# Attention, mixture of experts and a rational layer on one core: earlier casts, an earlier load of coefficients, other PSUM banks at two seams and fewer identity matmuls

## The chip, the core and the metric

The kernel runs on one core of one Trainium2 chip as a single program. The metric is the device time of one execution in microseconds (us). The program uses five instruction streams: TensorE (PE in the profile, with PEld for its weight loads), VectorE (DVE), ScalarE (ACT), GpSimd (POOL) and SyncE (SP), which issues most DMAs. Engines wait for one another through semaphores; a wait holds up everything behind it on the same engine.

## What is computed

Three stages follow one another (the reference, cut to what matters; `q`, `k`, `v` are 2 x 8 heads x 768 x 64):

```python
# 1 attention with 4 sink columns and a window of 128 back
scores = np.where(is_sink | in_window, scale * q @ k.T, -1e9)
a = np.exp(scores - scores.max(-1, keepdims=True)); a /= a.sum(-1, keepdims=True) + 1e-9
x = a @ v                              # as 1536 rows of 512
# 2 mixture of experts, top 1 of 8, for rows with x @ w_skip > 0 (about half)
y = gate * (np.maximum(x @ w1[e], 0) @ w2[e]); x = x + y
# 3 rational layer, d_ff = 2048
h = x @ w_in
g = (a0 + a1*h + a2*h*h + a3*h*h*h) / (1 + |b0|*|h| + |b1|*h*h + 1e-6)
out = g @ w_out
```

## The kernel before

Many operands are kept as two parts, a high part (a cast to the matmul type) and a low part (the original less the high part), so that products can be summed from parts. "Cast" and "subtract" below are these two operations. The program is a row of blocks, one for each stage (attention, routing, experts, rational), and a block begins only when all engines have ended the one before.

**Attention** works in 24 steps: 2 batches x 2 groups of 4 heads x 6 query tiles of 128. q and k of a group come in three thirds of 256 tokens; SP loads them in order (L150 to L170), and a third of the next group is loaded once the low part of the same third has been taken (L156, L160). In group 0 the parts are made by hand-written code: VectorE casts the first third of q (L409) and subtracts the first third of k and q (L411, L415), ScalarE casts the three thirds of k and the second and third of q (L385 to L397), and GpSimd subtracts all later thirds in order, k before q (L221 to L233). TensorE's loop (L323) runs for step j: `fill(j)`, `transpose(j-2)`, `score(j)` with the sinks' scores of step j+1, `weigh(j-3)`. A fill is a matmul of identity by identity whose result nobody reads; `WARM_UP` (L58) are run ahead of the first score, and `FILL` (L59) says how many stand before which steps. VectorE runs `softmax(j-1)`, `place_sinks(j)`, `normalise(j-4)` and now and then a cast of k for the next group (`high_k`, L463) in one in-order list; ScalarE runs `evacuate(j-2)`, `exponentials(j-1)` and casts of q. `weigh` accumulates into `sums_ps`, which lies in the bank `out_ps` (L92), and so waits until the step before has been normalised (L310).

**Experts** treat the active rows in tiles of 128 per expert; how many tiles there are is known only at run time, at most 19. GpSimd gathers the rows of a tile four tiles ahead and scatters the results; it tests each of the 19 numbers against the count twice (L1041, L1051), and ends by waiting for all scatters (L1069).

**Rational** treats the 1536 rows in 3 rounds of 4 tiles, and each round in 16 chunks of 128 columns of h. For chunk c of round m, TensorE's loop (L1328) runs `inner(c+3)` (12 matmuls into a bank of h), at c = 1, 4, 7, 10 four transposes for a tile of the next round (`turn`, L1089), and `outer(c)` (12 matmuls of g with w_out). There are three banks of h, so `inner(n)` waits until chunk n-3 has its g (L1290). One more bank, `t_ps` (L1123), takes the transposes. For each chunk ScalarE squares h, takes |b0 h|, starts denominator and numerator and later casts g; GpSimd adds the denominator (L1247), multiplies the numerator (L1249) and subtracts for the low part of g (L1240); VectorE takes the reciprocal (L1441) and two fused steps (L1443, L1446). In the first round ScalarE and GpSimd also split the last 12 rows of blocks of w_out (L1356, L1253). The six coefficients are loaded by SP at the start of the block, behind the first four tiles (L1197); ScalarE and VectorE wait for them before their first instruction (L1420, L1451).

```python
for c in range(C):                          # TensorE, L1329
    if c + LAG < C:
        inner(m, c + LAG)
    elif not last:
        inner(m + 1, c + LAG - C)
    for i in range(MT):
        if not last and c == turn(i):
            transpose(m + 1, i)
    outer(m, c, first)
```

## Time and profile before

| | us |
|---|---|
| median of 3 runs (583.17 to 583.65) | 583.53 |
| the profiled execution | 582.55 |
| its span, first to last instruction | 580.7 |
| TensorE busy | 548.1 (94%) |
| VectorE busy | 396.6 (68%) |
| ScalarE busy | 315.5 (54%) |
| GpSimd busy | 277.8 (48%) |

Attention fills the span to about 126 us, routing to about 160, the experts to about 292 and the rational layer the rest. The profile shows one execution; times in it run from the span's start. A row of the timeline gives start, duration, engine, line, operation, output and inputs, and how many equal instructions were merged; in square brackets stands how long the engine was idle before and what ended that. A matmul of 32-bit operands by the identity counts as two instructions, so that 4 fills are 8 instructions.

### The profile page before, as it was taken

Reading aid. Unit: us, or ns where it says so; the run is one execution under the profiler, and the core shown is the slowest. Engines: PE = TensorE matmul, PEld = TensorE weight load, DVE = VectorE, ACT = ScalarE, POOL = GpSimd, SP = SyncE. Lnnn points to the kernel's source line nnn. Section 1 sums busy time; section 2 is a strip of 40 time slices with the busy share of each in tenths; the row PEclk is TensorE's granted clock in tenths of the full one; section 3 lists DMA queues with packets and bytes.
Section 4 is the critical chain, followed back from the end, with each engine's and each line's share of the span. In section 5 each row is a group of like instructions: output and inputs, shape, how many; then the busy total and the mean of one; then the engine's idle time right before and its main releaser. Section 6 shows DMA issues by size and latency. Waiting matters only on the chain. (4 is left out here: it accounts for less than half of the span.)

```text
span 580.7 us, 9136 instructions
## 1 busy us (share of the span) xinstructions
PE 548.1 (94%) x3200; PEld 477.9 (82%) x3201; DVE 396.6 (68%) x426; ACT 315.5 (54%) x557; POOL 277.8 (48%) x233
## 2 busy tenths in 40 slices
PE   6999999989679999999678999999999999999997
PEld 6998999879679999999576888888888888888885
DVE  5668786613715445666517988988889888888883
ACT  4778776716004334546217776656655565755653
POOL 7756453000121111101007988976666767667663
PEclk9899999989779999999988999999999999999999
DMA  8945380039727679998240211100100000100002
GB/s 274 323 166 155 120 265 11 2 118 388 290 66 235 221 249 395 396 395 323 80 145 20 72 56 53 55 1 27 65 19 0 1 1 1 72 1 0 1 1 73
DMA packets 41256, 74.60 MB, mean 128 GB/s; under 512 B 15727, under 2 KB 15727, under 8 KB 41216
## 3 DMA queue, kind: packets, MB, share of 16 engines
q1 hardware_dynamic: 38048, 65.11, 31.7%
q10 hardware_dynamic: 1728, 5.24, 2.9%
q0 software_dynamic: 1440, 3.73, 2.0%
q8 instruction: 24, 0.39, 0.3%
q14 instruction: 16, 0.13, 0.1%
HBM read 63.26 MB, written 11.80 MB: 129 GB/s over the span
## 5 line engine op out<-in xcount | busy, mean ns | idle before, releaser
L1441 DVE RECIPROCAL den<-den 128x512 f32<-128x512 f32 x48 | 160.9, 3352 | 35.1 <-POOL den L1247 35.1
L1298 PE MATMUL moe_h_ps<-x_hi,work 128*128 128x512 f32 x384 | 97.1, 395 | 3.9 <-DVE g L1446 2.7
L1247 POOL TENSOR_TENSOR den<-den,side 128x512 f32<-128x512 f32 x48 | 62.2, 1296 | 79.1 <-ACT den L1371 79.1
L1298 PEld LDWEIGHTS moe_h_ps<-x_hi,work 128*128 128x128 f32 x384 | 72.7, 190 | 20.8 <-DVE g L1446 3.2
L912 PEld LDWEIGHTS h_ps<-x_tok,w_sb 128*128 128x128 f32 x576 | 67.0, 195 | 2.3 <-issue 1.7
L912 PE MATMUL h_ps<-x_tok,w_sb 128*128 128x128 f32 x576 | 67.3, 279 | 1.4 <-ACT x_tok L939 1.4
L1365 ACT ACTIVATE square<-moe_h_ps 128x512 f32<-128x512 f32 x48 | 28.6, 595 | 65.1 <-PE moe_h_ps L1298 65.1
L1240 POOL TENSOR_TENSOR g_lo<-g,g_hi 128x512 fp32r<-128x512 f32 x48 | 62.1, 1294 | 3.3 <-ACT g_hi L1393 3.3
L1249 POOL TENSOR_TENSOR g<-g,square 128x512 f32<-128x512 f32 x48 | 62.0, 1291 | 2.6 <-ACT g L1376 2.6
L1317 PE MATMUL o_ps<-w_out_hi,g_hi 128*128 128x512 f32 x144 | 57.6, 400 | 0.4 <-ACT g_hi L1393 0.4
L1318 PE MATMUL o_ps<-w_out_lo,g_hi 128*128 128x512 f32 x144 | 57.0, 396 | 0.0
L765 DVE TENSOR_TENSOR w_lo<-w_raw,w_hi 128x1024 fp32r<-128x1024 f32 x32 | 37.9, 1219 | 23.5 <-ACT w_hi L756 23.5
L1298 PE MATMUL moe_h_ps<-x_lo,work 128*128 128x512 f32 x192 | 51.7, 391 | 0.0
L319 PEld LDWEIGHTS out_ps<-v_sb,probsT 128*128 128x128 f32 x352 | 41.1, 192 | 5.5 <-issue 4.8
L319 PE MATMUL out_ps<-v_sb,probsT 128*128 128x66 f32 x352 | 44.3, 278 | 0.0
L1393 ACT ACTIVATE g_hi<-g 128x512 fp32r<-128x512 f32 x48 | 30.6, 637 | 24.3 <-DVE g L1446 17.0
L1298 PEld LDWEIGHTS moe_h_ps<-x_lo,work 128*128 128x128 f32 x192 | 36.4, 190 | 7.8
L1311 PE MATMUL o_ps<-w_out_hi,g_lo 128*128 128x512 f32 x144 | 41.1, 397 | 0.6 <-POOL g_lo L1240 0.6
L735 POOL DMA_INDIRECT xs<-rows_dram,slot_token x9 | 9.4, 1045 | 67.3 <-DVE x_tok L1017 51.9
L229 POOL TENSOR_TENSOR work<-k_raw,work 128x1024 fp32r<-128x1024 f32 x11 | 26.0, 2362 | 30.0 <-DVE work L468 26.9
L756 ACT ACTIVATE w_hi<-w_raw 128x1024 fp32r<-128x1024 f32 x32 | 31.5, 1047 | 16.1 <-PE y_ps L925 13.0
L367 ACT ACTIVATE probsT<-probsT_ps 128x512 f32<-128x512 f32 (+1 forms) x48 | 24.5, 560 | 28.3 <-PE probsT_ps L299 28.1
(176 smaller groups left out, 1052.3 us busy)
## 6 DMA issues: line engine op xcount, KB each, us to landing
w_raw<-in_w SPq DMA_DIRECT2D x32, 512.0 KB, 7.6
w_sb<-in_w SPq DMA_DIRECT2D x8, 2048.0 KB, 11.4
k_raw<-in_k SPq DMA_DIRECT2D x12, 512.0 KB, 3.5
q_raw<-in_q SPq DMA_DIRECT2D x12, 512.0 KB, 4.2
x_tok<-in_w_in ACTq DMA_DIRECT2D x8, 512.0 KB, 6.8
v_sb<-in_v SPq DMA_DIRECT2D x4, 768.0 KB, 6.4
rows_dram<-x_tok SPq DMA_DIRECT2D x2, 1536.0 KB, 6.5
mixed_dram<-x_tok SPq DMA_DIRECT2D x2, 1536.0 KB, 10.6
```

The source lines that it names most:

```text
L319: mm = pe.matmul(sums_ps[:, h, :], probsT[j % 2][:, h, side, :], v_sb[g][:, i - 1 + side, h, :], start=i < 2 and side == (1 if i == 0 else ...
L756: nc.scalar.activation(keep.w2_hi[:, f, :], keep.w2_raw[:, f, :], ACT.Copy).then_inc(keep.w2_hi_ready, 1)
L765: nc.vector.tensor_tensor(keep.w2_lo[:, f, :], keep.w2_raw[:, f, :], keep.w2_hi[:, f, :].bitcast(F32), ALU.subtract).then_inc(keep.w2_lo_r ...
L912: mm = pe.matmul(h_ps[:, f, :], w1_sb[par][:, k, f * P:(f + 1) * P], xT[:, k, :], start=k == 0, stop=k == z.KD - 1)
L1240: pool.tensor_tensor(g_lo[c % 2][:], g[c % DEEP][:], g_hi[c % 2][:].bitcast(F32), ALU.subtract).then_inc(g_lo_ready, 1)
L1247: pool.tensor_tensor(den[d][:], den[d][:], side[c % 2][:], ALU.add).then_inc(den_ready, 1)
L1249: pool.tensor_tensor(g[d][:], g[d][:], square[c % 2][:], ALU.mult).then_inc(num2_ready, 1)
L1298: mm = pe.matmul(h_ps[bank % HB][:], w[:, k, f], x[:, k, :], start=n == 0 and k == 0, stop=n == len(parts) - 1 and k == z.KD - 1)
L1311: return pe.matmul(o_ps[i][:], g_lo[c % 2][:, tok(i)], w_high(c), start=False, stop=c == C - 1)
L1317: pe.matmul(o_ps[i][:], g_hi[c % 2][:, tok(i)], w_high(c), start=c == 0, stop=False)
L1318: pe.matmul(o_ps[i][:], g_hi[c % 2][:, tok(i)], w_low(c), start=False, stop=False)
L1441: nc.vector.reciprocal(den[d][:], den[d][:]).then_inc(inv_ready, 1)
```

## The change

In attention the cast of q's first third moves from VectorE to ScalarE, behind the first cast of k; the low part of q's second third moves from GpSimd to VectorE, behind softmax(0). `WARM_UP` falls from 24 to 16, 6 fills (`WARM_SINKS`) are put before the first sinks' scores, and `FILL` goes from 8, 4, 4 and 8 before steps 2, 3, 25 and 26 to 6 and 1 before steps 3 and 25. The sums of the last step go to the bank `scores_ps[0]` instead of `out_ps`. The coefficients are loaded in attention, as the last load before the rows are stored, into a tensor that outlives the stages. In the experts GpSimd's tiles are put into nested stretches of 3, with a test in front of each. In the rational layer chunk 3 takes `t_ps` as a fourth bank, once; the later chunks of h use the three banks in turn, shifted by one. The transposes for the second round move to c = 4, 6, 8, 10, and the row loads for its third and fourth tile behind the weight loads of chunks 10 and 12. For the very last chunk VectorE adds the denominator and subtracts for the low part of g.

```diff
-    WARM_UP = 24
-    FILL = {2: 8, 3: 4, STEPS + 1: 4, STEPS + 2: 8}
+    WARM_UP, WARM_SINKS = 16, 6
+    FILL = {3: 6, STEPS + 1: 1}
...
+        def sums_of(j):
+
+            bank = scores_ps[0][:].rearrange("p h c -> p (h c)") if j == STEPS - 1 else out_ps[:]
+            return bank[:, 0:G * VW].rearrange("p (h c) -> p h c", h=G)
...
+            sp.dma_start(keep.coef_sb[:], coef.unsqueeze(0).to_broadcast([P, 6])).then_inc(keep.coef_loaded, 16)
...
-                pool.wait_ge(q_low_ready, count)
+                if count > 2:
+                    pool.wait_ge(q_low_ready, count)
...
+                if count == 1:
+
+                    continue
+                if count == 2:
+                    pool.wait_ge(q_low_ready, count)
...
+                    if j == 1:
+                        keep_warm(pe, keep, out_ps[:, 0:P], WARM_SINKS)
...
-                if j >= 1:
+                sums_ps = sums_of(j)
+                if j == STEPS - 1:
+                    pe.wait_ge(masked, STEPS)
+                elif j >= 1:
...
             high_k_act(0)
+            high_q(0)
             high_k_act(1)
...
-            dve.wait_ge(q_loaded[0], 16)
-            nc.vector.tensor_copy(q_split[0][:, :, c], raw[1][:, 0]).then_inc(q_high_ready, 1)
...
+            def low_q(p):
+
+                q_hi = q_split[0][z.DH:, :, third(p)]
+                dve.wait_ge(q_high_ready, p + 1)
+                nc.vector.tensor_tensor(q_hi, raw[1][z.DH:, p], q_hi.bitcast(F32), ALU.subtract).then_inc(q_low_ready, 1)
+
+            low_q(0)
...
+                if j == 1:
+                    low_q(1)
...
+        STRETCH = 3
...
-            for t in range(z.SLOT_TILES):
-                if t + XS_RING < z.SLOT_TILES:
-                    gather(t + XS_RING)
-                scatter(t)
+            def stretch(begin):
+
+                with pool.If(n > begin):
+                    for t in range(begin, min(begin + STRETCH, z.SLOT_TILES)):
+                        if t + XS_RING < z.SLOT_TILES:
+                            gather(t + XS_RING)
+                        scatter(t)
+                    if begin + STRETCH < z.SLOT_TILES:
+                        stretch(begin + STRETCH)
+
+            stretch(0)
...
-    def turn(i):
-
-        return 1 + 3 * i
...
+    LAST = ROUNDS * C - 1
+
+    def turn(m, i):
+
+        return 4 + 2 * i if m == 0 else 1 + 3 * i
...
+        def bank(n):
+
+            if n == HB:
+                return t_ps[:].rearrange("p k t -> p (k t)")
+            return h_ps[(n if n < HB else n - 1) % HB][:]
+
+        def bank_before(n):
+
+            return n - HB - 1 if n <= 2 * HB else n - HB
...
-            sp.dma_start(coef_sb[:], coef.unsqueeze(0).to_broadcast([P, 6])).then_inc(coef_loaded, 16)
...
-                    if c == EARLY + LEAD * (i - 1):
+                    if c == EARLY + 2 + 2 * i:
                         load(1, i)
...
-                    pool.wait_ge(den1_ready, n + 1)
-                    pool.tensor_tensor(den[d][:], den[d][:], side[c % 2][:], ALU.add).then_inc(den_ready, 1)
+                    if n != LAST:
+                        pool.wait_ge(den1_ready, n + 1)
+                        pool.tensor_tensor(den[d][:], den[d][:], side[c % 2][:], ALU.add).then_inc(den_ready, 1)
...
+                if n == MT:
+
+                    pe.wait_ge(g_ready, HB + 1)
...
-                    pe.wait_ge(g_ready, bank - HB + 1)
+                    pe.wait_ge(g_ready, bank_before(n) + 1)
...
+                    if n == LAST:
+
+                        dve.wait_ge(den1_ready, n + 1)
+                        nc.vector.tensor_tensor(den[d][:], den[d][:], side[c % 2][:], ALU.add).then_inc(den_ready, 1)
...
+                if last:
+
+                    dve.wait_ge(g_hi_ready, LAST + 1)
+                    dve.wait_ge(g_lo_ready, LAST)
+                    nc.vector.tensor_tensor(g_lo[LAST % 2][:], g[(C - 1) % DEEP][:], g_hi[LAST % 2][:].bitcast(F32), ALU.subtract).then_inc(g_lo_ready, 1)
```

## Rows read from the trace of the kernel before

**Rows 1.** The page, the chain that ended last, by line.

```profile
PE moe_h_ps L1298 22%; PE o_ps L1311 7%; PE o_ps L1318 7%; PE o_ps L1317 7%; DMA coef_sb<-in_coef 1%; PE x2T_ps L1278 1%; DVE den L1441 1%; POOL den L1247 0%; ACT x_hi L1352 0%; SPq L1196 0%; ACT den L1371 0%; POOLq L1098 0%; POOL g L1249 0%; POOL g_lo L1240 0%; ACT square L1365 0%
```

**Rows 2.** Busy time by stretch: length, then engines, clock, DMA share, GB/s.

```profile
60.00:100.00 40.00, 39.40 (x322) 36.53 (x321) 29.70 (x57) 28.24 (x70) 18.95 (x8) 1.00 0.42 136
340.00:560.00 220.00, 220.00 (x969) 179.24 (x968) 187.91 (x125) 134.20 (x218) 156.95 (x125) 1.00 0.07 22
```

**Rows 3.** Timeline of attention's first 24 us.

```profile
9.43 2.39 POOL L229 TENSOR_TENSOR work<-k_raw,work 128x1024 fp32r<-128x1024 f32 x1 [2.72 <-ACT work L338]
9.75 1.06 ACT L346 ACTIVATE early<-q_raw 128x1024 fp32r<-128x1024 f32 x1 [0.41 <-DMA q_raw<-in_q]
...
14.89 2.54 PE L490 MATMUL scores_ps<-ident 128*128 128x128 f32 x16
...
16.72 0.69 DVE L468 CAST work<-k_raw 128x1024 fp32r<-128x1024 f32 x1 [1.46 <-DMA k_raw<-in_k]
...
16.97 2.66 POOL L233 TENSOR_TENSOR early<-q_raw,early 64x1024 fp32r<-64x1024 f32 x1
...
19.94 1.23 DVE L426 SCALAR_TENSOR_TENSOR probs<-scores_ps,mask 128x1024 f32<-128x1024 f32 x1 [2.52 <-PE scores_ps L264]
...
22.69 1.71 ACT L377 ACTIVATE probs<-probs,neg_max 128x260 f32<-128x260 f32 x4
```

**Rows 4.** Timeline of VectorE around 283 us.

```profile
283.36 0.68 DVE L1031 TENSOR_TENSOR early<-x_tok,early 128x512 f32 x1
```

**Rows 5.** DMA issues of 13.75 to 13.9 us: count, KB, us to landing.

```profile
q_raw<-in_q SPq DMA_DIRECT2D x1, 512.0 KB, 4.3
```

**Rows 6.** Busy time by stretch, attention's ramp.

```profile
12.50:15.00 2.50, 0.55 (x5) 0.58 (x6) 1.78 (x2) 2.50 (x5) 2.33 (x2) 1.00 0.97 173
17.50:20.00 2.50, 2.50 (x16) 2.50 (x14) 0.06 (x1) 2.06 (x6) 2.33 (x2) 0.57 0.99 390
```

**Rows 7.** Timeline of the rational layer's first chunks.

```profile
299.19 0.20 ACT L1421 ACTIVATE b_abs<-coef_sb 128x1 f32<-128x1 f32 x1 [16.71 <-DMA coef_sb<-in_coef]
...
299.32 0.60 PE L1278 MATMUL x2T_ps<-ident,den 128*128 128x128 f32 x4
...
301.54 2.11 PE L1298 MATMUL moe_h_ps<-x_hi,work 128*128 128x512 f32 x8 [1.18 <-ACT x_hi L1352]
...
312.73 0.63 ACT L1393 ACTIVATE g_hi<-g 128x512 fp32r<-128x512 f32 x1 [2.62 <-DVE g L1446]
...
312.75 3.43 PE L1298 MATMUL moe_h_ps<-x_hi,work 128*128 128x512 f32 x8 [2.74 <-DVE g L1446]
...
317.19 0.39 PE L1317 MATMUL o_ps<-early,g_hi 128*128 128x512 f32 x1
```

**Rows 8.** Timeline of attention's end.

```profile
115.47 1.11 PE L490 MATMUL scores_ps<-ident 128*128 128x128 f32 x8
115.57 0.22 ACT L383 ACTIVATE sink_probs<-probs 128x16 f32<-128x16 f32 x1
...
119.96 2.00 PE L490 MATMUL scores_ps<-ident 128*128 128x128 f32 x16
```

**Rows 9.** Lines L1058 (from 287 us) and L1068: count, ns, first and last start.

```profile
L1058 POOL DMA_INDIRECT mixed_dram<-x_tok,slot_home x1: 975/975/975, 287.8 to 287.8; - x1
...
DMA to landing us min/median/max: 3.0/3.0/3.0
...
L1068 POOLq COMPARE_BRANCH  x2: 38/39/40, 290.4 to 290.8; - x2
```

**Rows 10.** Timeline of the last chunk.

```profile
566.55 0.78 ACT L1376 ACTIVATE g<-moe_h_ps,coef_sb 128x512 f32<-128x512 f32 x1
566.58 0.75 DVE L1446 SCALAR_TENSOR_TENSOR g<-moe_h_ps,coef_sb,den 128x512 f32<-128x512 f32 x1
566.73 1.29 POOL L1247 TENSOR_TENSOR den<-den,side 128x512 f32<-128x512 f32 x1 [1.74 <-ACT den L1371]
...
573.60 1.27 POOL L1240 TENSOR_TENSOR g_lo<-g,g_hi 128x512 fp32r<-128x512 f32 x1 [3.08 <-ACT g_hi L1393]
```

More of the change, by code:

```diff
@@ L44, in __init__, with attention @@
         assert self.N <= self.NOWHERE
-def attention(nc, z, keep, q, k, v, v_first, w_route, rows_dram, mixed_dram, n_sink, window):
+def attention(nc, z, keep, q, k, v, v_first, w_route, coef, rows_dram, mixed_dram, n_sink, window):
     G = z.H // 2
@@ L1087, in rational, with prepare @@
     LEAD = EARLY - 1
-    def turn(i):
-        return 1 + 3 * i
-    def prepare(i):
-        return turn(i) + LAG - 1
-    assert ROUNDS * MT == z.TT and ROUNDS >= 2 and MT == 4 and prepare(MT - 1) < C - LAG and EARLY % 2 == 0
+    LAST = ROUNDS * C - 1
+    def turn(m, i):
+        return 4 + 2 * i if m == 0 else 1 + 3 * i
+    def prepare(m, i):
+        return turn(m, i) + LAG - 1
+    assert ROUNDS * MT == z.TT and ROUNDS >= 2 and MT == 4 and EARLY % 2 == 0 and HB == LAG
+    assert prepare(0, MT - 1) < C - LAG and prepare(1, MT - 1) < C - LAG
     with ExitStack() as ctx:
@@ L1111, in rational @@
         x_lo = sb("x_lo", [P, 2, z.KD, NT], F32R)
-        coef_sb = sb("coef_sb", [P, 6])
+        coef_sb, coef_loaded = keep.coef_sb, keep.coef_loaded
         b1_abs = sb("b1_abs", [P, 1])
@@ L1255, in body @@
                         low_g(n - LAG_G, (c - LAG_G) % C)
-                if last:
-                    for c in range(C - LAG_G, C):
-                        low_g(m * C + c, c)
             pool.memset(den_bias[:], 1.0 + RATIONAL_EPS).then_inc(bias_ready, 1)
@@ L1281, in inner @@
             def inner(m, c):
-                bank = m * C + c
+                n = m * C + c
                 if c == 0:
                     pe.wait_ge(x_hi_ready, (m + 1) * MT)
-                if bank < HB:
-                    pe.wait_ge(x_lo_ready, bank + 1)
+                if n <= HB:
+                    pe.wait_ge(x_lo_ready, n + 1)
                 else:
-                    pe.wait_ge(g_ready, bank - HB + 1)
+                    pe.wait_ge(g_ready, bank_before(n) + 1)
                 f = slice(c * P, (c + 1) * P)
@@ L1293, in inner @@
                 parts = [(keep.w_in_hi, hi), (keep.w_in_lo, hi), (keep.w_in_hi, lo)]
-                for n, (w, x) in enumerate(parts):
+                for part, (w, x) in enumerate(parts):
                     if c == 0 and x is lo:
@@ L1297, in inner @@
                     for k in range(z.KD):
-                        mm = pe.matmul(h_ps[bank % HB][:], w[:, k, f], x[:, k, :], start=n == 0 and k == 0,
-                                       stop=n == len(parts) - 1 and k == z.KD - 1)
+                        mm = pe.matmul(bank(n), w[:, k, f], x[:, k, :], start=part == 0 and k == 0,
+                                       stop=part == len(parts) - 1 and k == z.KD - 1)
                 mm.then_inc(h_done, 1)
@@ L1334, in body @@
                     for i in range(MT):
-                        if not last and c == turn(i):
+                        if not last and c == turn(m, i):
                             transpose(m + 1, i)
@@ L1363, in start_chunk @@
                     act.wait_ge(num2_ready, n - 1)
-                h = h_ps[n % HB][:]
+                h = bank(n)
                 act.activation(square[par][:], h, ACT.Square).then_inc(square_ready, 1)
@@ L1411, in body @@
                     for i in range(MT):
-                        if not last and c == prepare(i):
+                        if not last and c == prepare(m, i):
                             high_x(m + 1, i)
@@ L1438, in body @@
                     n, d = m * C + c, c % DEEP
-                    h = h_ps[n % HB][:]
+                    h = bank(n)
+                    if n == LAST:
+                        dve.wait_ge(den1_ready, n + 1)
+                        nc.vector.tensor_tensor(den[d][:], den[d][:], side[c % 2][:], ALU.add).then_inc(den_ready, 1)
                     dve.wait_ge(den_ready, n + 1)
@@ L1447, in body @@
                     for i in range(MT):
-                        if not last and c == prepare(i):
+                        if not last and c == prepare(m, i):
                             low_x(m + 1, i)
+                if last:
+                    dve.wait_ge(g_hi_ready, LAST + 1)
+                    dve.wait_ge(g_lo_ready, LAST)
+                    nc.vector.tensor_tensor(g_lo[LAST % 2][:], g[(C - 1) % DEEP][:], g_hi[LAST % 2][:].bitcast(F32), ALU.subtract).then_inc(g_lo_ready, 1)
             dve.wait_ge(coef_loaded, 16)
@@ L1468, in program @@
         keep.w2_loaded = [ctx.enter_context(nc.semaphore(f"w2_loaded{s}")) for s in range(W2_SPLITS)]
+        keep.coef_sb = sb("coef_sb", [P, 6])
+        keep.coef_loaded = ctx.enter_context(nc.semaphore("coef_loaded"))
         keep.w2_hi_ready = ctx.enter_context(nc.semaphore("w2_hi_ready"))
@@ L1488, in program @@
             keep.rows_stored = ctx.enter_context(nc.semaphore("own_rows_stored"))
-            attention(nc, z, keep, q, k, v, v_first, w_route, rows_dram, mixed_dram, n_sink, window)
+            attention(nc, z, keep, q, k, v, v_first, w_route, coef, rows_dram, mixed_dram, n_sink, window)
             keep.w1_sb = [own(f"w1_sb{i}", [P, z.KD, z.F]) for i in range(2)]
@@ L1496, in program @@
             experts(nc, z, keep, w1, w2, rows_dram, mixed_dram, w_in, w_out)
-        rational(nc, z, keep, mixed_dram, w_out, coef, out)
+        rational(nc, z, keep, mixed_dram, w_out, out)
 def kernel(q, k, v, n_sink, window, moe_w_skip, moe_w_gate, moe_w1, moe_w2, moe2_w_in, moe2_w_out, moe2_a, moe2_b):
```

8 lines of the change are left out of this document (2 added, 6 removed).

## The prediction

> **What bounds the kernel now.** I read the chain that ended last first, then busy time by stretch, then the timeline at the five places the diff touches. The chain [rows 1] is almost wholly TensorE in the last stage: the four matmul lines of the chunk loop hold 43% of the span and the load of the coefficients is named with 1%. The windows [rows 2] say why: from 340 to 560 us TensorE is busy 220.00 of 220.00 us, and from 60 to 100 us, inside attention, 39.40 of 40.00. So inside the two long loops nothing is to be had without taking matmuls away, and the change takes none away there. What it can win lies at the seams: the ramp of attention, its end, the hand-over from the experts, the ramp of the chunk loop, the last chunk. A gain at a seam is kept, since what follows is TensorE-bound and starts earlier by as much.
>
> **Ramp of attention.** Before, VectorE casts q's first third and GpSimd does both low parts of the second third (2.39 us the one of k); TensorE runs 8 fills (2.54 us) ahead of score(2), whose softmax starts at 19.94 after 2.52 us of idle [rows 3].
> After: ScalarE's cast of q's second third still ends at 9.75 + 1.06 = 10.81 (it waits for data). VectorE's new subtract takes at most 2 x 0.68 = 1.4 us, the row of a 512-column one [rows 4]. Should GpSimd's k subtract (9.43 + 2.39 = 11.82) hold it back, it ends at 13.2. Softmax(1) follows: 1.23 for the masking, as much for the maximum, a small sum for the sinks: about 15.9. Then VectorE wants k of the next group, and that data lands at 16.72 as before: SP's issue depends on nothing the change moves. So here the new subtract costs nothing; its cover is this wait (0.8 us). The cast ends at 17.41; score(2) has no fills ahead and is there by then: after 13.2 come 4 transposes and 8 matmuls of 256 columns, as much as 20 matmuls of 128, and the fills' 16 of that size took 2.54, so it ends by 16.4; softmax(2) starts at 17.45, 2.5 us earlier.
> ScalarE is next late. It casts q of the next group, which is issued at 13.8 and lands 4.3 later, at 18.1 [rows 5], until 19.2, copies the transposes of step 1 (two halves of 512 columns, by its cast of 1.06 for 1024 some 1.1), and starts exponentials(2) at 20.3 against 22.69: **2.4 us**. GpSimd loses one subtract and is ahead. Bounds: 2.7 if ScalarE's order costs nothing; 0.8 if TensorE's clock falls. That happened before: busy 0.55 of 2.5 us, then a granted clock of 0.57 [rows 6], near the lower level of 1.2 GHz. After, I count no idle stretch over 1.4 us there; the 1.18 us ahead of 301.54 left 8 matmuls at 2.11 us, whereas behind 2.74 us of idle they took 3.43 [rows 7]. So I take 2.4.
>
> **End of attention.** Fills before transpose(23) go from 4 to 1: 1.11 x 3/4 = 0.83, but the packed sinks end at 115.57 + 0.22 = 115.79, which leaves 0.55 [rows 8]. The 8 fills (2.00 us) before the last weighing go; it also waited for the sums' bank, and writing into the scores' bank removes that wait, so it follows the weighing before at once: 1.95. Together **2.5 us** (2.0 if ScalarE's copies come late). TensorE works without a break instead of filling, so its clock has no new reason to fall.
>
> **Hand-over from the experts.** GpSimd runs false tests for the tiles that don't exist. Yet the last scatter lands at 287.8 + 3.0 = 290.8, the last test begins at 290.4, and the branch behind the wait is at 290.8 [rows 9]. The tests hide behind the landing; skipping them gives **0** (-0.3 to 0.3: a longer jump, a released wait). The stretch tests added earlier stand before waits on VectorE.
>
> **Coefficients.** The first cast waited for them until 299.19. Without that, the fourth tile's transposes (299.32 + 0.60) set the pace, plus a cast of 0.63 [rows 7]: first matmul at 300.6 against 301.54, **0.9 us**. The DMA joins SP's queue in attention behind the loads, ahead of a long wait for the last tiles: one issue of some 0.4 us that nobody awaits.
>
> **Fourth bank.** TensorE ended inner(2) 2.74 us before 312.75 [rows 7], at 310.0; now 309.1. Inner(3) need not wait for a bank and takes at most 2.11 + 1.1: until 312.3. Outer(0) needs g_hi(0): 312.73 + 0.63 - 0.9 = 312.46. It starts at 312.5 against 317.19: 4.7 us, 0.9 of it counted above, so **3.8 us** (the idle, and the slow matmuls after it, less a new wait of 0.6). Kept if the elementwise engines follow: per chunk TensorE needs 24 matmuls of 220.00/969 = 0.227 us [rows 2], 5.45 us; GpSimd, with four operations a chunk in this round, needs 4 x 1.28 [rows 10], 5.1 us. Narrow, but enough, and inner(4) to inner(6) reach one chunk further back. The moved transposes are as many as before; the first waits for a chunk that inner(7) already needed. The two later row loads stand behind weight loads issued some three chunks before their transposes, 16 us against a landing of about 4.
>
> **Last chunk.** VectorE's sum can start when it is free, 566.58 + 0.75 = 567.33, and takes 0.68 [rows 4]: 568.01. GpSimd's ended at 566.73 + 1.29 = 568.02 [rows 10]: nothing. The last low part, 0.68 instead of 1.27, is on the path to the last four matmul groups: 0.6 less a hop, **0.5 us**.
> But in the same moment GpSimd's product becomes ready, at 566.55 + 0.78 = 567.33. Rows show that the two engines delay each other: GpSimd's subtract that met VectorE's cast took 2.66 us, not 2.39 [rows 3]. If GpSimd goes first, the sum ends 1.29 us later. I take VectorE first, as its operation is queued behind its own and needs no signal.
> The Trainium skill (SBUF — State Buffer, "SBUF: two separate sides") says that a VectorE operation with two SBUF inputs and a GpSimd one that reads SBUF exclude each other for a whole instruction, whoever starts first. The row of 2.66 us agrees. By that rule the tie goes wholly to one side, which is rival B.
>
> **Sum.** 2.4 + 2.5 + 0 + 0.9 + 3.8 + 0.5 = 10.1 us. The profiled execution took 582.55 us for its span of 580.7 and would come to 572.4; it stands 1.0 under the median of the runs, 583.53, which would come to **573.4**. That is the forecast.
>
> **Rivals.**
> A: the clock falls in attention's ramp all the same, since 19 fills fewer run (24 + 24 before, 22 + 7 after). For: [rows 6]. Against: the shorter idle stretches. The ramp gains 0.8, not 2.4: 575.0. Chance 0.16.
> B: GpSimd takes the tie in the last chunk. The sum ends 1.3 later and so does all behind it: the last chunk costs 0.8 instead of giving 0.5; 574.7. Chance 0.12.
> C: the chunk loop can't keep its lead: GpSimd's 5.1 us, waits between engines added, exceed 5.45 in the 12 chunks that also split weights, and TensorE waits some 0.15 each: 1.9 us, 575.3. For: the margin of 0.35. Against: no wait in [rows 2] even though all four engines run there. Chance 0.10.
> D, slower: with fewer fills the clock stays at its lower level into attention's steady steps. From 19.94 to 119.96 us lie 22 steps [rows 3, 8], 4.5 us each; 8 matmuls at 3.43 against 2.11 say 1.6 times as long, 2.7 us more a step. It decides from the fourth slow step on (10.1/2.7); with eight it is 573.4 + 22 = 595. Against: from 60 to 100 us the clock is 1.00 on the same work [rows 2]. Chance 0.03.
> That the edits don't act is no rival as a whole, but the hand-over is such a part, and stands at 0.
>
> **How the numbers follow.** The forecast has 0.59, A 0.16, B 0.12, C 0.10, D 0.03. All but D are faster by more than 0.2%, 1.2 us, about what a measurement of this kernel can tell from no change; if A, B and C all came, 5 us would still be left. I give faster 0.94, same 0.03 (ramps that cover one another), slower 0.03. Low end: every term at its best (2.7, 2.5, 0.3, 0.9, 3.9, 0.6) gives 572.6; less the 1.0 between median and profiled run, 571.6. High end: A with C is 576.9; I take 577.0.
>
> **What would show it.** Right: softmax(2) starts near 17.45 and its idle is named k or q data; a granted clock of 1.00 from 15 to 25 us; one fill and then unbroken matmuls before the last normalise; the first chunk matmul 0.9 us nearer to the stage's start; inner(3) joined to inner(2) at about 0.23 us a matmul, outer(0) some 0.6 us behind it; VectorE's last sum at 0.68 us right behind the value before; GpSimd's drain before the last stage no sooner after the scatter than now. Wrong: low clock digits in the first slices, idle TensorE among the first 12 chunks put down to GpSimd, a last sum that waits for GpSimd.

## The result and the profile after

The changed kernel takes **577.43 us** (median of 5 runs, 577.21 to 579.70) against 583.53 (5 runs, 582.73 to 583.73) on the same chip: a ratio of 0.9911, interval 0.9892 to 0.9929. That is 6.1 us of the 10.1 forecast, and 0.4 us above the top of the range. The profiled executions differ by 5.1 us in span, 580.74 to 575.68 (before's stood 1.0 under its median, that of the changed kernel is the median), and that difference can be laid out stage by stage.

The page of the changed kernel, its chain by line, answers to [rows 1]. The load of the coefficients is gone from it, a load of x (`x<-mixed_dram`) stands there, and the four matmul lines keep their share:

```profile
PE moe_h_ps L1341 21%; PE o_ps L1360 7%; PE o_ps L1354 7%; PE o_ps L1361 7%; DVE den L1488 2%; DMA x<-mixed_dram 1%; PE x2T_ps L1321 1%; POOL den L1290 0%; DVE g L1493 0%; DVE moe_h_ps L1490 0%; ACT den L1414 0%; PE moe_h_ps L1321 0%; PE o_ps L512 0%; ACT g_hi L1436 0%; ACT square L1408 0%
```

The table gives the length of each stage in us, from the starts and ends of single rows in the timelines: the end of the last normalise, the first `h_ps` matmul of the second expert's tile, the issue of the last indirect store, the first inner and the first outer matmul of the rational layer, the end. It already holds the second and third profile of before and the second of after, taken later, and the two kernels among the experiments that the text comes back to most.

| stage | before | again | third | after | again | e3 | e9 |
|---|---|---|---|---|---|---|---|
| start to attention's end | 125.40 | 126.66 | 126.48 | 122.70 | 121.44 | 122.47 | 120.14 |
| to the second expert's first matmul | 56.03 | 56.00 | 57.39 | 58.79 | 59.17 | 57.16 | 55.69 |
| to the last indirect store | 106.42 | 106.40 | 106.40 | 106.47 | 106.68 | 106.40 | 106.40 |
| to the first inner matmul | 13.69 | 13.72 | 13.43 | 12.84 | 13.32 | 12.96 | 12.61 |
| to the first outer matmul | 15.65 | 15.67 | 14.05 | 11.84 | 11.85 | 11.85 | 11.85 |
| to the end | 263.55 | 263.52 | 263.52 | 263.04 | 263.07 | 263.06 | 263.08 |
| span | 580.74 | 581.97 | 581.27 | 575.68 | 575.53 | 573.90 | 569.77 |

Before and after in their first profiles: attention ends 2.70 us earlier (forecast 4.9), and the next stage, in which the change touches only GpSimd's loop, is **2.76 us longer**. All of attention's gain is gone when the second expert begins. What remains is made behind the experts: 0.85, 3.81 and 0.51. Three rows of before give its softmax(4), the end of its last normalise and its second expert's first matmul:

```profile
27.01 1.22 DVE L426 SCALAR_TENSOR_TENSOR probs<-scores_ps,mask 128x1024 f32<-128x1024 f32 x1
...
124.98 0.42 DVE L460 TENSOR_TENSOR x_tok<-out_ps,row_inv 128x256 f32<-128x256 f32 x1
...
181.43 7.30 PE L912 MATMUL h_ps<-x_tok,w_sb 128*128 128x128 f32 x64
```

**The ramp** of the changed kernel, in its timeline, beside [rows 3] (softmax(2) 19.94, exponentials(2) 22.69):

```profile
15.51 2.36 POOL L244 TENSOR_TENSOR early<-q_raw,early 64x1024 fp32r<-64x1024 f32 x1 [0.17 <-POOL work L235]
16.33 2.08 DVE L488 CAST work<-k_raw 128x1024 fp32r<-128x1024 f32 x1 [1.39 <-DMA k_raw<-in_k]
18.34 1.21 DVE L445 SCALAR_TENSOR_TENSOR probs<-scores_ps,mask 128x1024 f32<-128x1024 f32 x1
20.91 1.72 ACT L393 ACTIVATE probs<-probs,neg_max 128x260 f32<-128x260 f32 x4 [1.26 <-DVE neg_max L453]
21.12 0.58 PE L294 MATMUL out_ps<-k_sink,early 128*128 128x8 f32 x4 [2.24 <-DVE probs L468]
...
23.19 1.91 PE L312 MATMUL probsT_ps<-ident,probs 128*128 128x128 f32 x8
...
24.75 1.73 PE L275 MATMUL scores_ps<-work,early 128*128 128x256 f32 x8
...
26.51 1.22 DVE L445 SCALAR_TENSOR_TENSOR probs<-scores_ps,mask 128x1024 f32<-128x1024 f32 x1 [1.65 <-PE scores_ps L275]
```

VectorE's cast of k landed in GpSimd's subtract of q and took 2.08 us where before it took 0.69 [rows 3]: softmax(2) at 18.34, not 17.45. Then TensorE idles 2.24 us, and eight transposes take 1.91 us and eight matmuls 1.73. Softmax(4), 27.01 before, starts at 26.51: 0.50 us are left.

**Attention's end** has unbroken matmuls behind its one fill (x2) and ends with the last normalise, which answers to [rows 8]:

```profile
114.97 0.44 PE L512 MATMUL scores_ps<-ident 128*128 128x128 f32 x2
...
119.83 2.00 PE L335 MATMUL scores_ps<-v_sb,probsT 128*128 128x66 f32 x16
121.86 0.16 DVE L475 TENSOR_SCALAR row_den<-scores_ps 128x4 f32<-128x4 f32 x1 [1.74 <-PE scores_ps L335]
...
122.27 0.42 DVE L480 TENSOR_TENSOR x_tok<-scores_ps,row_inv 128x256 f32<-128x256 f32 x1
```

From softmax(4) to the end of the last normalise: 98.39 before, 96.18 after, so 2.2 us here.

**Between**, the place where the lead goes. TensorE's first expert ends its y matmuls, and the timeline of the changed kernel shows the next matmul 1.41 us late with nothing named as releaser. The line's own view names it: the test `n_e > 1` behind that tile. The first row is before's (eight branches; shortest, median and longest in ns), the next two are after's:

```profile
L852 PEldq COMPARE_BRANCH  x8: 78/223/379, 177.4 to 281.8; - x8
```

```profile
179.69 0.39 PE L949 MATMUL y_ps<-w_hi,hT_lo 128*128 128x512 f32 x1
181.49 1.71 PE L936 MATMUL h_ps<-x_tok,w_sb 128*128 128x128 f32 x13 [1.41 <-issue]
```

```profile
L876 PEldq COMPARE_BRANCH  x8: 74/213/3382, 175.9 to 282.0; - x8
```

The first of the eight, at 175.9, took 3382 ns. Before, the second expert's matmul started at 181.43 without a gap; after, at 181.49.

A second part of the 2.76 lies in the first expert's tile. These are the busy times from its first matmul to its first y matmul (length; PE, PEld, DVE, ACT, POOL busy; granted clock, DMA share, GB/s), before and after:

```profile
166.84:175.86 9.02, 9.02 (x69) 9.02 (x69) 1.12 (x2) 0.75 (x2) 2.01 (x2) 0.83 0.39 122
```

```profile
164.52:174.38 9.86, 9.86 (x69) 9.86 (x69) 1.12 (x2) 0.76 (x2) 2.01 (x2) 0.76 0.38 112
```

The same 69 matmuls take 0.84 us longer at a lower granted clock. So the 2.76 are 0.38 up to the first expert's first matmul (41.44 to 41.82), 0.84 by the clock, and 1.54 from the first y matmul to the second expert, where the branch stands.

**The rational layer** by its timeline, beside [rows 7]: the first inner matmul 0.74 us earlier, inner(3) directly behind inner(2) into the fourth bank, outer(0) at 312.64 with a wait of 0.67:

```profile
309.09 1.98 PE L1341 MATMUL x2T_ps<-x_hi,work 128*128 128x512 f32 x8
310.90 1.07 PE L1341 MATMUL x2T_ps<-x_lo,work 128*128 128x512 f32 x4
312.64 0.50 PE L1360 MATMUL o_ps<-early,g_hi 128*128 128x512 f32 x1 [0.67 <-ACT g_hi L1436]
```

**The last chunk**, beside [rows 10]. VectorE's sum went first and GpSimd's product, which became ready in the same moment, took 1.67 us:

```profile
562.95 0.68 DVE L1486 TENSOR_TENSOR den<-den,side 128x512 f32<-128x512 f32 x1
563.12 1.67 POOL L1292 TENSOR_TENSOR g<-g,square 128x512 f32<-128x512 f32 x1 [2.42 <-ACT g L1419]
...
569.16 0.69 DVE L1501 TENSOR_TENSOR g_lo<-g,g_hi 128x512 fp32r<-128x512 f32 x1 [0.70 <-ACT g_hi L1436]
```

### The profile page after: what moved, and what is told of

Read it like the earlier page. It is cut to its first block and busy times, and to the rows that moved or that the text cites. A ratio compares the mean times of both kernels' runs of the same rounds, so it can differ in the third digit from the quotient of the medians.

```text
span 575.7 us, 9048 instructions
## 1 busy us (share of the span) xinstructions
PE 540.8 (94%) x3162; PEld 469.0 (81%) x3163; DVE 399.8 (69%) x428; ACT 316.9 (55%) x558; POOL 274.4 (48%) x230
## 5 line engine op out<-in xcount | busy, mean ns | idle before, releaser
L1341 PE MATMUL moe_h_ps<-x_hi,work 128*128 128x512 f32 x376 | 94.2, 392 | 0.2 <-ACT x_hi L1395 0.2
L1341 PEld LDWEIGHTS moe_h_ps<-x_hi,work 128*128 128x128 f32 x376 | 70.5, 188 | 16.8 <-ACT x_hi L1395 0.4
L1341 PE MATMUL moe_h_ps<-x_lo,work 128*128 128x512 f32 x188 | 50.2, 389 | 0.0
L335 PEld LDWEIGHTS out_ps<-v_sb,probsT 128*128 128x128 f32 x336 | 39.3, 192 | 5.2 <-issue 4.5
L335 PE MATMUL out_ps<-v_sb,probsT 128*128 128x66 f32 x336 | 42.3, 278 | 0.0
L393 ACT ACTIVATE probs<-probs,neg_max 128x260 f32<-128x260 f32 (+2 forms) x96 | 39.1, 480 | 2.2 <-DVE neg_max L453 2.2
```

What stands on the lines that cost most here:

```text
L335: mm = pe.matmul(sums_ps[:, h, :], probsT[j % 2][:, h, side, :], v_sb[g][:, i - 1 + side, h, :], start=i < 2 and side == (1 if i == 0 else ...
L393: act.activation(row, row, ACT.Exp, bias=neg_max[j % 2][:, h:h + 1], scale=1.0).then_inc(exped, 1)
L1341: mm = pe.matmul(bank(n), w[:, k, f], x[:, k, :], start=part == 0 and k == 0, stop=part == len(parts) - 1 and k == z.KD - 1)
```

## The experiments

The runs were made in four lots, two on one chip and two on another; ratios and intervals are to before in the same lot. Before's single times spread by 5 us there (580.9 to 586.1 in one lot), so a mechanism is read from the profiles, and the times are used for what is larger.

### Which half of the change pays (e1, e2)

```diff
-    WARM_UP, WARM_SINKS = 16, 6
-    FILL = {3: 6, STEPS + 1: 1}
+    WARM_UP = 24
+    FILL = {2: 8, 3: 4, STEPS + 1: 4, STEPS + 2: 8}
...
-            high_q(0)
...
-                sums_ps = sums_of(j)
```

So begins e1: the changed kernel with the function `attention` of before, but for the load of `coef_sb`. e2 is the reverse: the kernel before with the changed `attention`, without that load.

> The changed kernel with the whole attention stage of before put back (casts, identity matmuls, last sums in the output bank); the early load of the coefficients and all edits behind the experts stay. Theory swallowed: attention's lead of 2.7 us is worth nothing by the time the experts' scatter is issued, so this kernel takes what the changed one takes, 577.0 to 577.9 us, its last indirect store is issued at 287.6 to 288.2 us, and what lies behind it brings 0.37 + 0.48 + 3.81 + 0.45 = 5.1 us. Rival kept: the lead is kept and something behind the experts costs what is missing, so this kernel is 2.2 to 2.7 us slower than the changed one, 579.6 to 580.2.

> The kernel before with the new attention stage alone (first casts on ScalarE, fewer identity matmuls, last sums in the bank of the scores). Theory swallowed: attention ends 2.5 to 2.9 us earlier and the last indirect store is issued at 287.6 to 288.2 as before, so the time is within 0.3 us of before, 583.2 to 583.8. TensorE's code up to the experts' loop is the same as in the changed kernel, so the branch behind the first expert's tile takes about 3.4 us again and the second tile's first matmul is at 181.2 to 181.8. Rival kept: 2.2 to 2.7 us faster, 580.8 to 581.3.

Measured: e1 579.75 us, ratio 0.993 (0.9902 to 0.9958); e2 583.52, ratio 1.0013 (0.9987 to 1.004). The new attention alone brings nothing, as "swallowed" had it; its last indirect store was issued at 288.38, and its branch took 3642 ns. e1's microseconds are those of "kept", but that line was counted from the changed kernel's first 577.43; on this chip, in the next lot, the changed kernel itself took 579.02, and its ratio, 0.9933, is e1's. So the times too speak for "swallowed". e1's store came later than "swallowed" had it: its attention ended at 126.54, 1.14 us later than in the first profile of before, with the clock at its lower level from 13.6 to 20.4, and its store came at 290.59, as in before's third profile (290.27). From there to the end it took 288.18 us, the changed kernel 287.72: what the change brings behind the experts is in it whole. A single profile of before is too narrow a base for terms of 1 us, so two more were taken below.

### The branch (e3, after again, e11)

```diff
             def first(n):
+                with pe.If(n < 1):
+                    keep_warm(pe, keep, y_ps[:, 0:P], 19)
                 with pe.If(n > 0):
                     transpose(0)
```

n, the count of all tiles, is never 0 here, so the 19 matmuls are code that is stepped over. e11 has 5 in place of 19.

> The changed kernel with 19 identity matmuls written ahead of TensorE's loop over the experts in a branch that is never taken: as many instructions as the new attention stage has fewer, so that the code of the loop lies where it lay before, and nothing more is executed than one branch. Theory code: the 3.38 us branch behind the first expert's tile is code that was not there yet, and that depends on where the code lies: it falls to under 0.5 us, the first matmul of the second expert starts 1.3 to 1.6 us earlier (179.9 to 180.3), and the kernel takes 575.7 to 576.3. Rival data: TensorE waits there for a transfer or an engine that the profile does not name, at a fixed time: the gap stays, first matmul at 181.3 to 181.7, time 577.2 to 577.7.

> The changed kernel as it is, beside the three that follow. Theory code: TensorE's branch behind the first expert's tile takes 3.2 to 3.8 us in this execution too, since it hangs on where the code lies and not on chance. Rival chance: it takes under 0.5 us. Time between 577 and 578.5 us.

> The changed kernel with five identity matmuls instead of nineteen in the branch that is not taken. Theory code in pieces: the branch finds its target in what has been loaded or does not, so it takes either 3.2 to 3.8 us or under 0.5, whichever side of an edge five matmuls leave it on. Rival in proportion: the wait shrinks with the shift, to 2.4 to 2.8 us.

The longest of the eight branches in e3, in the changed kernel's second profile, and in e11:

```profile
L876 PEldq COMPARE_BRANCH  x8: 78/223/472, 175.6 to 280.0; - x8
```

```profile
L876 PEldq COMPARE_BRANCH  x8: 74/213/3582, 174.8 to 281.3; - x8
```

```profile
L876 PEldq COMPARE_BRANCH  x8: 78/223/1587, 177.2 to 281.6; - x8
```

e3's second expert starts at 179.63 without a gap, its span is 573.90, its time 578.24 (0.992, 0.9893 to 0.9947); after again took 579.02 in its lot (0.9933, 0.9904 to 0.9961). The medians can't tell the two apart, and both lie above the times expected; what the edit does is read from the profiles. The slow branch is not chance: 3.38, 3.64 and 3.58 us in the three profiles with the shorter code, 1.59 in e11, and at most 0.48 in the fourteen others, ten of which have the new attention and, like e3, code added ahead. The DMA view shows what is waited for. In the 9.8 us before the branch (166 to 175.8) the changed kernel has two queues at work (packets, MB, share of 16 engines' time):

```profile
q10 hardware_dynamic: 144, 0.52, 18.4%
q0 software_dynamic: 160, 0.52, 18.3%
```

and e3, from 166 to 175.5, a third, one packet of code:

```profile
q10 hardware_dynamic: 144, 0.52, 20.2%
q0 software_dynamic: 160, 0.52, 16.6%
q8 instruction: 1, 0.02, 0.7%
```

That packet comes 5.1 us ahead of the branch in e3, 0.9 us ahead in e11 (branch 1.59 us, and no gap of TensorE behind it), and only 1.0 us behind the branch's start in the changed kernel. In the four profiles with a slow branch (the changed kernel's two, e2, e11) the branch ends 1.4 to 1.6 us behind the end of that packet. The records don't say whose code a packet holds; I read it so: it is fetched when TensorE comes to a certain place in its code, and removing identity matmuls in attention moved that place behind the branch. e11 refutes both lines as written, neither all or nothing nor in proportion: by this reading the branch waits for what the fetch still lacks.

### The ramp: the clock (e4, e7) and the port (e5)

```diff
                     if j == 1:
                         keep_warm(pe, keep, out_ps[:, 0:P], WARM_SINKS)
+                    if j == 3:
+                        keep_warm(pe, keep, sink_ps[:, P:2 * P], 18)
```

e7 has 9 in place of 18, and 10 in the branch not taken.

> The changed kernel with 18 identity matmuls into a free bank ahead of the sinks' matmuls of attention's fourth step, where TensorE idles for 2.24 us up to 21.12. Theory clock: it is that idle time that lets the clock fall, so the transposes at 23.2 take 1.0 to 1.1 instead of 1.91, the scores at 24.75 1.2 instead of 1.73, and softmax(4) starts at 25.0 to 25.5 instead of 26.51; attention ends 1.0 to 1.4 us earlier (all stages behind it shift, the routing's w2 pieces take part of it back: time 576.4 to 577.4). Rival: the clock falls anyhow, or softmax(4) waits for VectorE: 26.3 to 26.6 again.

> The kernel with the code of the experts' loop in its place, and nine identity matmuls (not eighteen) ahead of the sinks of attention's fourth step; ten more stand in the branch not taken. Theory clock: nine take 2.0 to 2.2 us and end before the sinks may start at 21.1, so the clock stays at its upper level and softmax(4) starts at 25.0 to 25.5 instead of 26.3; 0.7 to 1.3 us faster than without them. Rival: the clock falls again in 20 to 26 us: 26.0 to 26.6.

e4: softmax(4) at 26.02, 577.36 us (0.9895, 0.987 to 0.9919). The clock stayed up and the transposes took 1.04, but the eighteen ran for 4.18 us, until 22.76, and pushed them from 23.19 to 23.99: right on the clock, wrong on the price (its time lies in the range expected). e7: softmax(4) at 25.21, 574.77 us (0.9872, 0.9834 to 0.9909). But the changed kernel's own second profile has no fall there either, and softmax(4) at 25.08. Its busy time by stretch, ahead of it the first profile's row (length, PE, PEld, DVE, ACT, POOL busy, granted clock, DMA share, GB/s):

```profile
20.00:26.00 6.00, 4.51 (x27) 4.42 (x28) 4.71 (x9) 3.40 (x9) 4.26 (x3) 0.72 1.11 291
```

```profile
20.00:26.00 6.00, 4.58 (x40) 4.50 (x41) 5.55 (x10) 4.19 (x11) 4.27 (x3) 1.00 1.09 292
```

The same gap of TensorE, two clocks. With nothing added ahead of the sinks and the cast still on VectorE, eight of nine profiles have the fall near 22 us; with identity matmuls there, none of two. In e8 and e12 it lasted longer and came again at 48 us, and attention ended at 125.52 and 125.31, with the same attention that ended at 121.44 in after again. e8's row, with columns as above:

```profile
48.00:52.00 4.00, 4.00 (x26) 4.00 (x25) 1.52 (x6) 2.51 (x6) 2.79 (x2) 0.61 0.20 46
```

e7's nine matmuls may make the fall less likely; two profiles don't show it, nor what they are worth on the mean.

e5, on top of e3:

```diff
-                    if i % 2 == 1 and n + 1 < GROUPS:
+                    if i % 2 == 1 and n + 1 < GROUPS and j != 2:
                         high_k((n + 1) * THIRDS + i // 2)
...
+                            if n == 0 and i == 1:
+                                high_k_act(0, 1)
                             high_q((n + 1) * THIRDS + i // 2)
```

> The kernel with the code of the experts' loop put back in its place (19 matmuls in a branch not taken), and in it the one cast of k that VectorE does ahead of softmax(2), for the first third of the next group, on ScalarE. Theory port: that cast, 2.08 us beside GpSimd's subtract and begun only when its data had landed, holds softmax(2); without it softmax(2) starts at 14.8 to 15.4 instead of 18.3, the sinks of step 4 no longer wait, TensorE has no gap of 2.2 us and the clock stays, and softmax(4) starts at 24.0 to 25.0 instead of 26.3; attention ends 1.3 to 2.3 us earlier and the kernel is 0.8 to 2.3 us faster than the same one without this edit. Rival: the ramp is bound by ScalarE, which takes the cast: softmax(4) at 26.0 to 27.0, no gain.

```profile
15.09 1.21 DVE L447 SCALAR_TENSOR_TENSOR probs<-scores_ps,mask 128x1024 f32<-128x1024 f32 x1
...
16.72 1.04 ACT L354 ACTIVATE work<-k_raw 128x1024 fp32r<-128x1024 f32 x1
...
19.76 1.71 ACT L393 ACTIVATE probs<-probs,neg_max 128x260 f32<-128x260 f32 x4
...
23.99 1.22 DVE L447 SCALAR_TENSOR_TENSOR probs<-scores_ps,mask 128x1024 f32<-128x1024 f32 x1 [0.61 <-PE scores_ps L275]
```

Its timeline: softmax(2) at 15.09, softmax(4) at 23.99, attention's end at 120.17 against 122.47; 575.22 us (0.9879, 0.9839 to 0.9918). The cast on VectorE was the bound of the ramp, through its collision with GpSimd's subtract (the "port" of the expectation) and already by standing ahead of softmax(2) while it waits for its data. Not all of the 2.30 us between e3's softmax(4), 26.29, and e5's is the cast's, since e3 has the fall of the clock and e5 has not: with the clock up in both the step is 1.09 (25.08 in after again to 23.99), with the fall in both 1.04 (e3 to e10, which has e5's edit and a fall at 21.2: 25.25).

### The transfers of the weights (e6)

e3 with, in the routing's SP queue:

```diff
-                for rows in (rows_dram, mixed_dram):
+                for rows in (rows_dram, mixed_dram)[:2 - b]:
...
                 sp.dma_start(keep.w1_sb[e][:], w1[e].rearrange("(k p) f -> p k f", p=P)).then_inc(keep.w1_loaded[e], 16)
+            sp.dma_start(mixed_dram[z.S:2 * z.S, :].rearrange("(t p) d -> p t d", p=P),
+                         keep.x_tok[:, z.QT:2 * z.QT, :]).then_inc(keep.rows_stored, 16)
             load_w2_pieces(sp, z, keep, w2[1], 0)
```

> The kernel with the code of the experts' loop put back in its place, and the store of the second half of x into the mixed rows (1.5 MB) issued behind the experts' weights instead of ahead of them. Theory weights: the routing's last 1 us of lead is lost because ScalarE's splits of w2 wait for that transfer, so the last copy of a turned tile of x comes 18.2 to 18.9 us behind the last normalise instead of 19.75, and the kernel is 0.5 to 1.4 us faster than the same one without this edit. Rival: the routing is bound by TensorE's transposes at the low clock whatever the transfers do: 19.5 to 20 us, no gain.

ScalarE's second split of w2, first in the changed kernel's timeline, then in e6's, which has no wait:

```profile
137.79 1.06 ACT L778 ACTIVATE w_hi<-w_raw 128x1024 fp32r<-128x1024 f32 x1 [1.33 <-DMA w_raw<-in_w]
```

```profile
135.49 1.06 ACT L780 ACTIVATE w_hi<-w_raw 128x1024 fp32r<-128x1024 f32 x1
```

The last copy of a turned tile came 17.45 us behind the last normalise (122.77 to 140.22), sooner than expected; 575.33 us (0.987, 0.9838 to 0.9901). The routing is bound by this transfer.

### The fourth bank (e8)

e3 with:

```diff
-            if n == HB:
-                return t_ps[:].rearrange("p k t -> p (k t)")
-            return h_ps[(n if n < HB else n - 1) % HB][:]
+            return h_ps[n % HB][:]
```

and the waits of three banks.

> The kernel with the code of the experts' loop in its place, and the fourth bank of h taken away: the fourth chunk's inner matmuls go to the first bank again and wait for its g. Theory bank alone: the 3.81 us between the first inner and the first outer matmul were all the bank's, so these lie 15.5 to 15.9 us apart again instead of 11.85, and the time is 3.6 to 4.0 us over the same kernel with it. Theory bank and clock: before had the clock at its lower level there (313.2, 3.4 us) and paid some 1.6 us for it by chance; where it stays up the two lie 14.0 to 14.2 us apart, as in the kernel with the new attention alone (14.09), and the bank is worth 2.1 to 2.4 us.

```profile
313.17 2.11 PE L1341 MATMUL moe_h_ps<-x_hi,work 128*128 128x512 f32 x8 [2.73 <-DVE g L1493]
```

inner(3) waits 2.73 us as before, but its eight matmuls take 2.11 us, not 3.43 [rows 7]; from first inner to first outer 14.04. The bank is worth 2.2 us, as the second theory had it; 1.6 of the 3.81 were the clock's. Time 581.29 (0.9962, 0.9944 to 0.9981).

### Before twice more, and the two small terms (e12, e13)

> The kernel before as it is, for a second profile of it. Theory chance: the profile that the forecast was read from was quick between attention's end and the experts' scatter (162.45 us; the kernel with the old attention and the new last stage took 164.05) and slow at the first outer chunk (15.65 us behind the first inner one, with the clock down at 313.2): this one takes 163.3 to 165 and, where the clock stays up there, 14.0 to 14.2. Rival: 162.2 to 162.8 and 15.5 to 15.8 again, and the lead is lost to the change alone. TensorE's branch behind the first expert's tile takes 0.3 to 0.5 us under both.

> The kernel before once more, for a third profile: the same expectations as for the second one, by each theory.

Attention's end to the last indirect store: 162.40 and 163.79; first inner to first outer: 15.67 with the clock down at 314.5, and 14.05 with it up. Each theory got one of the two: before has both courses, and the forecast was read from the one that is short behind attention and long at the first chunk. The row of inner(3) in the second and the third profile:

```profile
314.02 3.43 PE L1298 MATMUL moe_h_ps<-x_hi,work 128*128 128x512 f32 x8 [2.74 <-DVE g L1446]
```

```profile
314.89 2.11 PE L1298 MATMUL moe_h_ps<-x_hi,work 128*128 128x512 f32 x8 [2.74 <-DVE g L1446]
```

e12 and e13 undo one edit each in e3:

```diff
-                    if n == LAST:
-
-                        dve.wait_ge(den1_ready, n + 1)
-                        nc.vector.tensor_tensor(den[d][:], den[d][:], side[c % 2][:], ALU.add).then_inc(den_ready, 1)
...
+                if last:
+                    for c in range(C - LAG_G, C):
+                        low_g(m * C + c, c)
```

```diff
+            sp.dma_start(coef_sb[:], coef.unsqueeze(0).to_broadcast([P, 6])).then_inc(coef_loaded, 16)
```

> The changed kernel with the experts' loop in its place (19 matmuls in a branch not taken) and the last chunk's two sums and subtract back on GpSimd as before. Theory: 0.4 to 0.5 us more between the first outer matmul and the end, 263.5 instead of 263.06. Rival: VectorE only takes over what GpSimd had time for: 263.0 to 263.2.

> The changed kernel with the experts' loop in its place and the six coefficients loaded at the head of the last stage as before. Theory: the first inner matmul comes 0.3 to 0.6 us later behind the last indirect store, 13.3 to 13.6 instead of 12.96. Rival: the first tiles of x set it: 12.8 to 13.1.

e12 (the first diff; GpSimd also adds the last denominator again): 263.78 from the first outer matmul to the end against 263.06, so the last chunk's edits are worth 0.7 in this setting, more than either line said, against 0.5 between before and after. Time 578.97 in one run, with attention slow as told above. e13 (the second, in the last stage): 13.54 from the store to the first inner matmul against 12.96, so 0.6 for the early load, as its theory had it; 576.66 in one run. One pair of profiles would not show that, since the changed kernel's own two differ by 0.48 (12.84 and 13.32). But the thirteen with the early load lie at 12.62 to 13.32 and the five without it at 13.43 to 14.16.

### Both seams (e9), and more identity matmuls in the routing (e10)

e9 is e3 with the edits of e5 and e6. e10 is e9 with:

```diff
-    WARM_COUNT, WARM_GATHER = 12, 12
+    WARM_COUNT, WARM_GATHER = 18, 16
```

and 9 in the branch not taken.

> The changed kernel with three edits together: the code of the experts' loop in its place (19 matmuls in a branch not taken), the one cast of k on ScalarE, the store of the second half of the mixed rows behind the experts' weights. Theory each seam pays by itself once the branch is gone: softmax(4) at 23.9 to 24.3, the last copy of a turned tile 17.2 to 18.0 behind the last normalise, the last indirect store issued at 281.3 to 282.6, a profiled span of 569.3 to 570.8, and a median 1.0 to 3.0 us under those with one of the edits (575.2 and 575.3). Rival: the two seams share a limit, the transfers of the weights, so the median stays at 574.5 to 575.5.

> As the one with both seams, and ten more identity matmuls in the routing, six behind the counts and four behind the slots, where TensorE idles before the first tile of the experts and the clock is at its lower level in every profile; the code of the loop stays where it was (nine in the branch not taken). Theory clock: the first tile of the experts then runs at the upper level sooner, and from its first matmul to the second expert's first 13.1 to 13.9 us pass instead of 14.6 to 15.4; 0.7 to 1.6 us faster than with both seams alone. Rival: the matmuls of the slots wait behind the identity ones (153.0 instead of 151.6), and what is gained is lost there.

e9: softmax(4) at 24.02, the last copy 18.16 behind the last normalise, last store at 282.23, span 569.77, **571.45 us** (6 runs, 571.11 to 576.43; ratio 0.9812, 0.9782 to 0.9842). The copy missed its range by 0.16, and the gain in time is more than expected. The seams pay by themselves; e9 is 12 us under before in its lot, and 6.0 under the changed kernel's first median. e10: 571.53 (0.9795, 0.9774 to 0.9817), no different, and 15.05 us from the first expert's first matmul to the second's against e9's 14.67. The clock theory of e10 falls, and the rival's delay was not seen either: `slots_ps` was read at 151.94 in both, though e10's attention, the same code with a fall of the clock, had ended 1.10 us later (121.24).

## Why the prediction was wrong, point by point

**"A gain at a seam is kept"** is the step that failed. It was argued from the two long loops, where TensorE is busy throughout [rows 2]; between them lie the routing and the start of the experts, which the prediction read no row of. There the lead of 2.70 became -0.06. What took it: TensorE's branch, 1.54 us with 1.41 of gap on its engine, shown by e3, where the gap is gone, and by the packet of code that is late; 0.84 of the clock in the first expert's tile; and 0.38 ahead of it. The clock's part is the draw of an execution and not shown to be the change's: the same stretch took 9.02, 9.02 and 10.53 us in three profiles of before. With it the whole stage took 56.0, 56.0 and 57.4 us there, 57.65 in e1 with the same attention, and 56.8 to 58.1 in the seven with the new attention, the old order of the loads and no late code: of the four with the old attention, the forecast was read from one of the two shortest. The transfers did not eat the lead: SP issued the loads behind attention 2.70 us sooner too (124.08 against 126.78). And where the code came in time a lead was handed on: in those seven attention ended anywhere from 120.17 (e5) to 125.52 (e8), and the stage behind took 57.05 and 57.10 in these two. So the sentence failed on what it left out, the code behind an edit and the clock in the next stage, and not because such a lead is always lost. That removing matmuls moves the code behind them, and so when it is fetched, appeared among no costs.

**Ramp, 2.4.** It gave 0.50 in the first profile and 1.93 in the second (27.01 to 25.08). At exponentials(2), where the prediction had its 2.4 (20.3), 1.78 were there (20.91); the rest went on the way to softmax(4). Two terms were wrong. "The cast ends at 17.41" took the row of 0.69; it took 2.08, since GpSimd's subtract of q, which had lost its predecessor, now ran from 15.51 and covered it (the data came at 16.33, 0.39 sooner than taken). I had named this collision for the last chunk [rows 3] and not looked for it here. The Trainium skill (SBUF — State Buffer, "SBUF: two separate sides") says that the pair of ports which VectorE and GpSimd share is locked for a whole instruction by whichever starts first. The row agrees nearly: the cast, begun at 16.33, ended at 18.41, 0.54 us after GpSimd's 17.87, where it takes 0.69 by itself. And the count "no idle stretch over 1.4 us" was wrong: the sinks of step 4 wait for VectorE, 2.24 us. Rival A, the clock, came in this profile and not in the second. Its price was taken as the difference to a gain of 0.8, for which no row is given, and the collision was not in it. Before's ramp has such a stretch as well, and the forecast was read from the mildest: softmax(4) starts at 27.01 in it, with the clock down from 16.2 to 19.6, but at 28.34 and 28.06 in the other two profiles and at 28.14 in e1, with the clock down for some 7 us (13.5 to 20.4 in the third). Against those the changed kernel's ramp gave 1.6 to 3.3.

**End of attention, 2.5:** 2.2, by the steps named: 0.36 of the 0.55 at the fills before transpose(23), and 1.84 of the 1.95 at the last weighing.

**Hand-over 0 and coefficients 0.9:** together 0.85, from 13.69 to 12.84. The stage behind the store came 0.37 us sooner, just above the bound of 0.3, and the early load gave 0.48 (0.6 by e13): the first tile's transposes now wait for x. The 0.37 is not shown to be the edit's: from the store to the new stage's first GpSimd instruction it took 4.87, 4.59 and 4.59 us in before and 4.49 to 4.74 in the fourteen profiles with the skipped tests.

**Fourth bank, 3.8:** 3.81, and right by half luck. 2.2 us are the bank's (e8 14.04, before's third profile 14.05, both with the clock up), 1.6 are the slow matmuls behind the idle. The prediction named these two parts in its bracket but took the second as sure. The loop kept its lead, so rival C is out: first outer matmul to the end is not longer than before.

**Last chunk, 0.5:** 0.51, and VectorE took the tie, as chosen; rival B is out.

**Range.** Its high end was rivals A and C together; no bound stood for a lead that is lost behind its seam. 577.43 needs that, and it was no rival.

## What to carry to other kernels

A lead won early must be followed through every stage behind it: late code and a lower clock took all of it here. An edit that adds or removes instructions also moves the code behind it: look for the longest branch of each engine, and where one is late, shift the code before judging the edit. One profile is one draw of the clock: a term that rests on slow matmuls behind an idle stretch is priced both ways.

## What was not expected of the hardware

- A taken branch waited, by the reading above for its code, 3.4 to 3.6 us in three profiles, 1.59 with 5 identity matmuls written ahead of it in a branch not taken, and 0.36 to 0.47 with 19, though none of these ran.
- In the same place of the same code the granted clock falls in one execution and not in another: at 22 us in attention's ramp, at 48 (e8, e12: some 3 us each over attention), at 313 in before, and for longer or shorter in the first expert's tile (0.83 in before's first profile over 9.02 us, 0.71 in its third over 10.53). The time of a run follows it: e2 took 580.1 us at a mean granted clock of 0.976 and 587.3 at 0.959.
